# Expert tiles with x and h turned through square DMAs and VectorE, h in two halves, routing of the first tiles two strips sooner, and another order of the experts

## The edit

- x no longer goes to TensorE: SyncE moves the gathered rows in four quarters into a new buffer, and VectorE turns them in squares, as h was turned before. The host lays `w1` out in the order of rows that results.
- h is moved and turned in two halves of 512 columns, each with a semaphore of its own, and `mm2` signals after its first half; the layout of `w2` follows.
- gathers are issued one tile further ahead.
- SyncE handles the tiles from 24 on in branches, so it moves only the tiles there are.
- the steps of the first tiles' routing stand about two strips sooner.
- the experts, ranked by number of tokens from 0, are visited in the order 0, 1, 2, 7, 3, 6, 4, 5.
- in VectorE, `scale_y(2, ...)` and the first split of the second expert's weights come after h of tile 3 instead of before it.

```diff
-EXP_AT, RANK_AT, SLOTS_AT = 3, 5, 13
+EXP_AT, RANK_AT, SLOTS_AT = 3, 5, 11
...
             ffn_blocks(one)
+            def h_by_quarter(t, n):
+
+                sp.wait_ge(s_relu, 2 * t + n + 1)
+                if t:
+                    sp.wait_ge(s_th, 2 * t + n - 1)
+                for b in range(QT):
+                    sp.dma_start(h_q[n][b * QL:(b + 1) * QL, :].rearrange("i (a f) -> i a f", a=QT),
+                                 h_sb[:, n * 512 + b * P:n * 512 + (b + 1) * P]).then_inc(s_hq[n], 16)
+
+            def x_by_quarter(t):
+
+                sp.wait_ge(s_gx[t % 2], 16 * (t // 2 + 1))
+                if t >= 2:
+                    sp.wait_ge(s_tx, t - 1)
+                for b in range(QT):
+                    sp.dma_start(x_q[t % 2][b * QL:(b + 1) * QL, :].rearrange("i (a f) -> i a f", a=QT),
+                                 x_in[t % 2][:, b * P:(b + 1) * P]).then_inc(s_xq[t % 2], 16)
...
+            def ending(j):
+
+                with sp.If(n_tiles > j):
+                    tile(j - 1, 2 if j + 1 < NT else 1)
...
-            def h_by_quarter(t):
...
-                for b in range(QT):
-                    sp.dma_start(h_q[b * QL:(b + 1) * QL, :].rearrange("i (a f) -> i a f", a=QT),
-                                 h_sb[:, b * FE // QT:(b + 1) * FE // QT]).then_inc(s_hq, 16)
-
-            for t in range(NT):
-                h_by_quarter(t)
-            sp.wait_ge(s_hq, 16 * QT * NT)
...
-            def tile(j, q, more=True):
+            def tile(j, q, pair, more=True):
                 if more:
-                    pool.wait_ge(s_tx, j + 2)
-                    gather(j + 3, 1 - q)
+                    gather(j + 4, q, pair + 2)
                 scatter(j, q)
...
-                go(dve.tensor_scalar(of_first, turn_e, float(E // 2), None, ALU.is_equal))
-                done(dve.tensor_scalar(number, turn_e, float(E // 2 + 1), None, ALU.is_equal))
-                done(dve.tensor_tensor(turn_e, turn_e, of_first, ALU.add))
-                done(dve.tensor_tensor(turn_e, turn_e, number, ALU.subtract))
+                done(dve.tensor_scalar(of_first, turn_e, 2.0, -2.0, ALU.mult, ALU.add))
+                go(dve.tensor_tensor(of_first, of_first, turn_e, ALU.max))
+                done(dve.tensor_scalar(number, turn_e, -2.0, float(2 * E + 1), ALU.mult, ALU.add))
+                done(dve.tensor_tensor(turn_e, of_first, number, ALU.min))
...
+            def tile_x_transposed(t, q, pair):
+
+                dve.wait_ge(s_xq[q], 16 * QT * (pair + 1))
+                if not (isinstance(t, int) and t == 0):
+                    dve.wait_ge(s_ulo, t)
+                dve.transpose(ps_tx.rearrange("p (k i a) -> p a k i", a=QT, i=QL),
+                              x_q[q].rearrange("p (a k l) -> p a k l", a=QT, l=QL)).then_inc(s_tx, 1)
...
             late_gates()
-            split_low(1, 1, 0)
-            scale_y(2, 0, 16)
...
             h_low(TA - 1)
+            scale_y(2, 0, 16)
+            split_low(1, 1, 0)
+            tile_x_transposed(TA + 1, 1, TA // 2)
             tile_x_low(TA + 1)
...
-            dve.wait_ge(s_tlo, 2 * final + 2)
-            dve.sem_inc(s_th, 2 * (NT - NT0))
...
-            def x_transpose(t, q, arrived):
-                pe.wait_ge(s_gx[q], arrived)
-                if not (isinstance(t, int) and t == 0):
-                    pe.wait_ge(s_ulo, t)
-                for k_ in range(KD):
-                    last = pe.transpose(ps_tx[:, k_ * P:(k_ + 1) * P], x_in[q][:, k_ * P:(k_ + 1) * P], eye)
-                last.then_inc(s_tx, 1)
```

More of the change, by code:

```diff
@@ L131, in build @@
         GSf = GS[:].bitcast(F32).rearrange("p b a t -> p (b a t)")
-        h_q = GSf[:, 0:FE]
+        h_q = [GSf[:, n * 512:(n + 1) * 512] for n in range(2)]
         y_last = sb("y_last", [P, D], F32)[:]
+        x_squares = sb("x_squares", [P, 2, D], F32)
+        x_q = [x_squares[:, i, :] for i in range(2)]
         ARENA = 47 * 256
@@ L294, in build @@
         s_thi, s_tlo, s_uhi, s_ulo = sem("hT_high"), sem("hT_low"), sem("tile_xT_high"), sem("tile_xT_low")
-        s_m2, s_y = sem("mm2_done"), sem("y_scaled")
-        s_hq = sem("h_by_quarter")
+        s_m2, s_m2a, s_y = sem("mm2_done"), sem("mm2_first_half_read"), sem("y_scaled")
+        s_xq = [sem(f"x{i}_by_quarter") for i in range(2)]
+        s_hq = [sem(f"h_half{n}_by_quarter") for n in range(2)]
         def at1(j):
@@ new lines, in tile @@
+            def tile(j, ahead=2):
+                if ahead >= 2:
+                    x_by_quarter(j + 2)
+                h_by_quarter(j + 1, 0)
+                h_by_quarter(j + 1, 1)
+            x_by_quarter(0)
+            x_by_quarter(1)
+            store(NBLK - 1)
+            x_by_quarter(2)
+            for t in range(TA + 1):
+                h_by_quarter(t, 0)
+                h_by_quarter(t, 1)
+                if t == 0:
+                    x_by_quarter(3)
+                elif 2 <= t < TA:
+                    x_by_quarter(t + 2)
@@ L452, in _ @@
+            for j in range(TA, NT0 - 1):
+                tile(j)
+            sp.wait_ge(s_tabs, 1)
+            n_tiles = sp.value_load(ntile_i[0:1, 0:1], min_val=NT0, max_val=NT)
+            def ending(j):
+                with sp.If(n_tiles > j):
+                    tile(j - 1, 2 if j + 1 < NT else 1)
+                    if j + 1 < NT:
+                        ending(j + 1)
+                        sp.sem_inc(s_left, 1)
+            ending(NT0)
             for s in range(SUB):
                 sp.wait_ge(s_room[s], 16 * (NBLK + 1))
-            def h_by_quarter(t):
[L456 to L460, removed]
-                for b in range(QT):
-                    sp.dma_start(h_q[b * QL:(b + 1) * QL, :].rearrange("i (a f) -> i a f", a=QT),
-                                 h_sb[:, b * FE // QT:(b + 1) * FE // QT]).then_inc(s_hq, 16)
@@ L507, in _, with gather @@
             early_bound = pool.to_reg(EC * P - 1)
-            def gather(t, q):
+            def gather(t, q, pair):
+                if not (isinstance(t, int) and t < 2):
+                    pool.wait_ge(s_xq[q], 16 * QT * pair)
                 pool.tensor_copy(src_c[q], src_i[:, bass.ds(t, 1)]).then_inc(s_ic, 1)
@@ L539, in _ @@
             stored(EC // SUB)
-            gather(0, 0)
-            gather(1, 1)
+            gather(0, 0, 0)
+            gather(1, 1, 0)
             pool.wait_ge(s_idx, 1)
[L543 to L546, removed]
+            gather(2, 0, 1)
+            gather(3, 1, 1)
+            scatter(0, 0)
             pool.wait_ge(s_src, 2)
             stored(NBLK)
[L549 to L552, removed]
+            gather(4, 0, 2)
+            tile(1, 1, 0)
+            tile(2, 0, 1)
+            tile(3, 1, 1)
             pool.wait_ge(s_idx, 2)
@@ L559, in _ @@
             with pool.Fori(TA // 2, NT0 // 2 - 1) as i:
-                tile(2 * i, 0)
-                tile(2 * i + 1, 1)
-            tile(NT0 - 2, 0)
+                tile(2 * i, 0, i)
+                tile(2 * i + 1, 1, i)
+            tile(NT0 - 2, 0, NT0 // 2 - 1)
             def ending(j):
                 with pool.If(n_tiles > j):
-                    tile(j - 1, (j - 1) % 2, j + 2 < NT)
+                    tile(j - 1, (j - 1) % 2, (j - 1) // 2, j + 3 < NT)
                     if j + 1 < NT:
@@ L702, in relu @@
                 if not (isinstance(t, int) and t == 0):
-                    act.wait_ge(s_hq, 16 * QT * t)
+                    act.wait_ge(s_hq[n], 16 * QT * t)
                 act.activation(h_sb[:, n * 512:(n + 1) * 512], ps_h1[n], ACT.Relu).then_inc(s_relu, 1)
@@ L709, in h_high @@
                     if not (isinstance(t, int) and t == 0):
-                        act.wait_ge(s_m2, t)
+                        act.wait_ge((s_m2a, s_m2)[n], t)
                     act.activation(th[0][:, n * 512:(n + 1) * 512], ps_th[n], ACT.Copy).then_inc(s_thi, 1)
@@ L777, in _ @@
                 elif j == 2:
+                    split_high(1, 1, 0)
+                elif j == 3:
                     act.wait_ge(s_gs, 1)
                     load_next(0, 1, expert(1))
-                if j >= TA - 2:
-                    split_high(1, 1, j - (TA - 2))
-                    load_next(1, j - (TA - 2), expert(2))
+                    load_next(1, 0, expert(2))
+                    split_high(1, 1, 1)
+                    load_next(1, 1, expert(2))
             refill(TA, 0, steer(TA))
@@ L796, in _ @@
             ending(NT0)
-            act.sem_inc(s_relu, 2 * (NT - NT0))
             for p in range(2):
@@ L1041, in route_early @@
                     first_expert()
+                elif g == 7:
+                    place(0, EC, early)
                 elif g == 8:
-                    place(0, EC, early)
+                    early_slots()
                 elif g == 9:
[L1045 to L1048, removed]
+                    lanes(0, EC // 2)
+                elif g == 10:
+                    lanes(EC // 2, EC)
+                elif g == 12:
                     early_indices()
```

(56 more changed lines are left out.)

## The computation

```python
def _moe2_ref(x, w_gate, w1, w2) -> np.ndarray:
    ...
    logits = x @ w_gate
    expert_idx = np.argmax(logits, axis=1)
    ...
    gate_w = probs[np.arange(N), expert_idx]
    ...
    for e in range(E):
        mask = expert_idx == e
        ...
        xe = x[mask]
        h = np.maximum(xe @ w1[e], 0.0)
        ye = h @ w2[e]
        out[mask] = gate_w[mask, None] * ye
```

## The kernel as it stood

| what | value |
|---|---|
| time, median of 3 | 1018.24 us (1018.14 to 1019.88) |
| the profiled execution | 1017.83 us, its span 1015.8 us |
| PE busy over the span | 966.4 us (95%) |
| DVE, ACT, POOL busy | 52%, 43%, 14% |
| 725 to 775 us | PE busy 50.00 of 50.00, granted clock 1.00, DMA share 0.42 |
| 775 to 875 us | PE busy all the time, clock 1.00, DMA share 0.58 and 0.57 |
| 875 to 925 us | PE busy all the time, clock 1.00, DMA share 0.72 |
| 675 to 700 us | PE busy 22.04 of 25.00, clock 0.93 |
| 960 to 985 us | PE busy 19.66 of 25.00, clock 0.86 |
| 985 to 1016 us | PE busy 7.89 of 31.00, clock 0.62 |

### Its profile

The page is one execution under the profiler, slowest core; times in us unless marked ns, Lnnn a source line. Parts: engine busy times, 40 slices in busy tenths (PEclk is TensorE's granted clock), DMA queues, the critical chain, the costliest instruction groups (busy, mean ns, idle before and its releaser), DMA issues.

```text
span 1015.8 us, 17344 instructions
## 1 busy us (share of the span) xinstructions
PE 966.4 (95%) x5736; PEld 834.4 (82%) x5737; DVE 528.3 (52%) x1062; ACT 439.5 (43%) x756; POOL 139.6 (14%) x171
## 2 busy tenths in 40 slices
PE   6999999999999999999999999998999999999682
PEld 5888888888888888888888988887888888888561
DVE  3653455454455455455455695665334535667640
ACT  2764444444444444543544556234223324455530
POOL 3012101001001001002001002021221122222110
PEclk9999999999999999999999999999999999999886
DMA  9523211111111112112111014287346536867754
GB/s 327 183 102 132 73 39 46 52 42 65 55 40 63 46 37 76 39 46 74 34 40 43 32 52 151 79 257 240 83 104 170 172 83 172 252 178 248 263 174 100
DMA packets 48360, 113.34 MB, mean 112 GB/s; under 512 B 6238, under 2 KB 23262, under 8 KB 42656
## 3 DMA queue, kind: packets, MB, share of 16 engines
q1 hardware_dynamic: 38880, 64.43, 21.0%
q10 hardware_dynamic: 4608, 33.56, 9.3%
q0 software_dynamic: 4800, 14.42, 5.2%
HBM read 82.50 MB, written 13.89 MB: 95 GB/s over the span
## 4 chain that ended last, share of the span: by engine, by line
PE 77%; DVE 6%; DMA 5%; issue 3%; ACT 3%; ACTq 2%; SPq 1%; POOL 0%; DVEq 0%; POOLq 0%
PE ps L1394 25%; PE ps L1377 25%; PE ps L1498 10%; PE ps L1483 9%; PE ps L1290 3%; DMA GS<-arena 2%; PE ps L1298 2%; ACT W L692 1%; DMA arena<-x_rows,arena 1%; PE ps L1315 1%; DVE W L1097 1%; PE ps L1467 1%; DVE ps L1110 1%; SPq L462 1%; PE ps L1307 1%
## 5 line engine op out<-in xcount | busy, mean ns | idle before, releaser
L1394 PE MATMUL ps<-W,GS 128*128 128x512 f32 x1152 | 280.0, 396 | 1.8 <-DVE GS L870 1.8
L1377 PE MATMUL ps<-XS,W 128*128 128x384 f32 x1536 | 278.9, 336 | 2.1 <-DVE XS L833 1.6
L1377 PEld LDWEIGHTS ps<-XS,W 128*128 128x128 f32 x1536 | 269.4, 188 | 8.0 <-DVE XS L833 1.8
L1394 PEld LDWEIGHTS ps<-W,GS 128*128 128x128 f32 x1152 | 212.3, 188 | 51.1 <-issue 3.1
L1498 PE MATMUL ps<-W,XS 128*128 (+1 forms) x696 | 173.8, 407 | 14.9 <-DVE XS L1116 13.8
L866 DVE SCALAR_TENSOR_TENSOR arena<-ps,arena 128x384 f32<-128x384 f32 x128 | 71.1, 556 | 207.1 <-ACT arena L642 207.0
L1498 PEld LDWEIGHTS ps<-W,XS 128*128 128x128 f32 x696 | 134.2, 196 | 44.3 <-issue 16.2
L1483 PE MATMUL ps<-W,XS 128*128 (+1 forms) x696 | 165.1, 392 | 0.0
L638 ACT ACTIVATE arena<-ps 128x384 f32<-128x384 f32 x128 | 62.8, 491 | 221.3 <-PE ps L1377 188.8
L1483 PEld LDWEIGHTS ps<-W,XS 128*128 128x128 f32 x696 | 131.4, 189 | 27.6 <-issue 0.4
L881 DVE CUSTOM_DVE_ANT_0 arena<-arena 128x512 bf16<-128x512 f32 x168 | 115.0, 724 | 0.0
(11 more groups left out here) (167 smaller groups left out, 574.1 us busy)
## 6 DMA issues: line engine op xcount, KB each, us to landing
arena<-w ACTq DMA_DIRECT2D x32, 1024.0 KB, 6.5
GS<-arena SPq DMA_DIRECT2D x132, 128.0 KB
arena<-kT SPq DMA_DIRECT2D x24, 256.0 KB, 2.9
arena<-qT SPq DMA_DIRECT2D x24, 256.0 KB, 3.4
arena<-v SPq DMA_DIRECT2D x24, 256.0 KB, 4.1
arena<-k SPq DMA_DIRECT2D x24, 256.0 KB, 4.4
x_rows<-arena SPq DMA_DIRECT2D x24, 256.0 KB, 5.4
arena<-w_out SPq DMA_DIRECT2D x4, 1024.0 KB, 5.2
```

The lines of the kernel that those rows point to most:

```text
L1377: last = pe.matmul(ps_h[g % 2], w_in_s[a][:, g // 4, k_, (g % 4) * P:(g % 4 + 1) * P], xs[half][b][:, k_, :], start=(k_ == 0 and a + b == ...
L1394: last = pe.matmul(ps_x[s], GS[:, g % 2, a, s * P:(s + 1) * P], w_out_s[b][:, g, :], start=(g == 0 and a + b == 0), stop=(g == GF - 1 and ...
```

## Measured

Run time went up by 0.59%.

The changed kernel takes 1023.18 us (median, 1020.45 to 1027.02) where the kernel before takes 1017.78 us in the same comparison: a ratio of 1.0059, 95% interval 1.0048 to 1.0071. It is slower by about 6 us. The profiled execution took 1021.45 us, its span is 1019.7 us.

A forecast was written before the change was run, and what follows sets the result against it. The prediction took TensorE to bound the kernel from 631 us, never idling between 725 and 925 us. Transposes, tail, waits with slow clock, less small pieces: 10 + 11 + 18 - 2 = 37 us gained, so 981 us, range 970 to 995.

The forecast's parts named there:

- The transposes leave TensorE's queue: On TensorE, 29 tiles each lose x transposes of 0.36 us, about 10 us in all; VectorE takes about 0.7 us a tile.
- The tail goes: At the end, SyncE's h moves for nonexistent tiles go and the end follows the last scatter: about 11 us gained.
- Waits and slow clock give back 18 us: Mostly at the last small experts: about 13 us of waits for h and x and 5 us of slow clock gained.
- The small pieces cost 2 us: SyncE moves three times as many pieces, of 512 bytes; gathers, h and weights come later at dense refills: 2 us charged.
- The strongest way to the other side: Small pieces saturate DMA engines; 29 tiles each wait over 1.4 us more, eating 39 us: 1022 us; slower given 0.03.
- a slack of one whole tile for h: In the tile loop, h has about one whole tile of slack, which was held against late arrival making every tile wait.

## Looking back

### Why the prediction was wrong

The forecast was 981 us, a gain of 37 us; the kernel became 5 to 6 us slower and took 1023 us. The main cause is the move of x away from TensorE: with x alone put back on TensorE and the rest left changed, the kernel took 1011.3 us, a ratio to the kernel before of 0.9955 (0.9923 to 0.9987) instead of 1.0059 (1.0048 to 1.0071). So this part costs about 10.5 us, 7 to 14 us as an estimate from the two intervals, where it was to bring 10 us.

**The transposes leave TensorE's queue and take about 10 us with them, since TensorE never idles; VectorE is far from full.** This is the step that failed. In tiles without a weight split (plain tiles) it holds: 10.88 us instead of 11.37 us. But that TensorE never idled did not mean that it alone set the pace. In a tile with a split, the chain of relu, high part of x, weight split by ScalarE, weight split by VectorE, turns of h and next relu took 11.43 us beside TensorE's 11.37 us: two limits of one length, of which the busy row shows only one. The change took 0.49 us from one and laid 1.27 us on the other, so that the chain took 12.70 us. Of the 1.27 us, the high part of x came 0.60 us later, as it had to wait for a turn that stands behind the scaling of y in VectorE's order, and the split came another 0.67 us later: ScalarE idled 0.96 us before it where it had idled 0.27 us. The chain of waits shows its register reads in that gap, which ran during earlier work in the kernel before; that they fill all of it is not shown. Over the splits that start between 870 and 935 us, relu to split took 1.5 to 2.0 us before, 3.1 to 4.3 us in the changed kernel, and 1.8 to 2.0 us with x back on TensorE. In the longest of these tiles the turn waited also for the moved rows of x to land, 1.15 us, and in a later one 2.68 us. No run parts the turn from SyncE's moves of x, so how much of the 10.5 us is due to each is open. Twelve tiles have such a split. From `mm2` of tile 11 to that of tile 28 the kernel before took 206.7 us, the changed one 212.7 us, and 205.3 us with x back on TensorE. So putting x back gained 7.4 us there, less than 1.27 us in each of twelve tiles, because h then landed late in some of them. That VectorE is busy 54% of the span says nothing of where in a tile its work is done.

On the choice of engine, the Trainium skill, VectorE: DVE Perf Modes, section Rules for kernel authors, advises TensorE for a transpose of 128x128 where PSUM is an acceptable destination, and VectorE for 32x32 blocks. The run with x back on TensorE agrees with that here, with 10.5 us. On the chain, the Trainium skill, PSUM — Partial Sum Buffer, section Engine vs sequencer instructions, says that the queues of ScalarE and VectorE are strictly first in, first out; the traces agree: VectorE's turns of h start at 924.67 us, as its split of 4.49 us from 920.26 us ends, with no wait for a landing between them.

**The tail goes, about 11 us.** Right. With this part alone put into the kernel before it took 1002.4 us against 1016.2 us, a ratio of 0.9872 (0.9835 to 0.9909) or 13 us, and the end of the span came 5.2 us after the last matmul instead of 19.8 us.

**Waits and slow clock give back 18 us.** Wrong in sign: the idle time before `mm2` rose from 14.9 to 38.8 us, and the mean granted clock over the span stayed as it was, 0.979 after 0.980. The waits of the last tiles were taken for an effect of the order of the experts. With the old order put back the times did not differ (ratio 1.0083, interval 1.0043 to 1.0123, against 1.0059), and the waits only stood elsewhere. And the wait that the moved early split was to save, 3.0 us at tile 3, came back larger, 10.0 us at tile 4: ScalarE now issues the load of those weights and waits 5.8 us for it in the same tile, and it issues it late, at 697.1 us, since its high part of x first waits 2.7 us for the turn on VectorE. With x back on TensorE the issue came at 692.9 us and TensorE stood 5.8 us there, so a part of this wait belongs to the move of x. With loads and splits back in their old place and x still on VectorE the wait was 8.2 us at tile 3 and the time not to be told apart (ratio 1.0070, 1.0031 to 1.0109).

**The small pieces cost 2 us.** Their issue costs nothing that can be seen: with half as many issues for h the kernel took 1022.3 us, a ratio of 1.0053 (1.0030 to 1.0077) beside 1.0059. Where weight loads are in flight, small moves land late: with the second expert's loads in their old place h could be turned only 13.2 us after its last issue, and `mm2` waited 8.2 us. But the larger moves of the kernel before land late as well, as its copy with the shorter tail shows: 3.6 us from issue to landing in the median and 10.4 us at most, against 2.8 and 9.2 us for h in the changed kernel. No run isolates the size of the pieces, so their part of those waits is open.

**The sooner routing** was not in the sum at all; it was put at nothing without a reason. TensorE stood 4.8 us before the slot matmuls (those that work out where the first tiles' tokens go), at a place where VectorE had routing, logits and a weight split to do between two strips. With the slots one strip later the kernel took 1018.4 us (ratio 1.0012, 0.9992 to 1.0032, instead of 1.0059), about 5 us less; its one trace shows only 1.6 us of that.

**The strongest way to the other side** was put at 1022 us, by small pieces that saturate the DMA engines and make every tile wait 1.4 us. (Its sum was loose: 39 us eaten would end at 1020 us, and 1022 us takes 1.4 us in each of 29 tiles, 41 us.) The time was almost that, by luck, as the mechanism was not: plain tiles do not wait at all, and the DMA share between 725 and 775 us was 0.40. Any delay was set aside by pointing to a slack of one whole tile for h; in a tile with a split VectorE turned h only behind its split, so that the slack was not there.

In all: 13 us gained by the tail, 10.5 us lost by x and 5 us by the routing leave 2.5 us of loss; the other 3 to 4 us of the 6 are not told apart, and such parts need not add up, since a wait taken away in one place can return in the next.

### What to carry to other kernels

Before work is moved off the busiest engine, follow one period of the loop on the other engines, in the most crowded kind of iteration, from an event to the same event of the next one, and compare its length with the busiest engine's period. Where the two were equal, as here with 11.43 and 11.37 us, nothing was gained by a shorter queue, and what was added to the other loop, 1.27 us and more, lengthened the tile. Look too at what is issued after the last useful store: 13 us lay there, the largest gain of this change, in transfers for tiles that did not exist.

### What the runs showed of the hardware

- A DMA issue of SyncE takes its queue 0.64 to 0.66 us here (8 issues in 5.10 us, 4 in 2.62 us), for moves of 64 KB and of 128 KB alike. Halving the count gained little in a plain tile all the same: the issues began later, the data landed 3.4 us after the last issue instead of 2.5 us, and both halves were then turned in a row.
- Landing times of the same small moves differ widely with what else is in flight: 2.5 us after the last issue in a plain tile, 13.2 us beside weight loads.
- TensorE stood idle for 4.8 us before 609.9 us. Its granted clock was 1.00 between 602 and 605 us (2.4 GHz) and 0.50 between 610.4 and 613 us (1.2 GHz), and nine matmuls of a strip took 4.19 us there instead of 2.25 us. So behind this wait the next nine matmuls cost 1.9 us more.
